# w_ch1's product for pairs of chunks by Strassen's algorithm

## What was changed

Chunk 0 stays a plain product, but by units: unit g holds rows g and g + 8 of the hidden features (two slabs). Chunks 1 to 8 become four pairs of 8 units. For a unit, w_ch1's block (A: two feature halves by two row blocks) and the pair's tokens (B: two feature halves by two chunks) are 2 x 2 blocks, multiplied by the Winograd form of Strassen's algorithm: seven block products P1 to P7 of 6 matmuls each, where the plain product has eight. The sums S1 to S4 of weights and T1 to T4 of tokens are made by GpSimd. Partial sums are made partly by accumulation in PSUM, partly by ScalarE copies to SBUF and VectorE additions. w_ch1 and w_ch2 no longer stay in SBUF: two slots each are loaded, summed and split again for every unit, 40 times. The output of `second` is added to `r_buf` (u itself, which is the residual) in SBUF after every unit. The seven block products and the eight groups of the second product (6 matmuls each) alternate in TensorE's order. The loops over chunks are unrolled.

```diff
+UN = MT // 2
+NPAIR = (NCH - 1) // 2
+LASTU = UN * (NPAIR + 1) - 1
+OP_A11, OP_A12, OP_A22, OP_S1, OP_S3, OP_S2, OP_S4 = range(7)
+OP_A21 = OP_S1
+OP_B11, OP_B21, OP_T1, OP_T4, OP_T2, OP_B22, OP_T3 = range(7)
...
+            def load_w1(g):
+                m, s = g % UN, g % 2
+                if g >= 2:
+                    sp.wait_ge(f1_done.sem, f1_done.done(g - 2))
+                d1 = w_ch1.rearrange("(k p) n -> p k n", p=P)
+                top, low = slice(m * P, (m + 1) * P), slice((m + UN) * P, (m + UN + 1) * P)
+                nc.sync.dma_start(w1_full[:, s, OP_A11:OP_A12 + 1, :].rearrange("p o (k n) -> p (o k) n", k=2),
+                                  d1[:, :, top]).then_inc(ld_w1[s], 16)
+                nc.sync.dma_start(w1_full[:, s, OP_A22, :].rearrange("p (k n) -> p k n", k=2), d1[:, 2:4, low]
+                                  ).then_inc(ld_w1[s], 16)
+                a21 = w1_full[:, s, OP_A21, :] if is_plain(g) else w1_a21[:, s]
+                nc.sync.dma_start(a21.rearrange("p (k n) -> p k n", k=2), d1[:, 0:2, low]).then_inc(ld_w1[s], 16)
+            def load_w2(g):
+                m, s = g % UN, g % 2
+                if g >= 2:
+                    sp.wait_ge(f2_done.sem, sum_n(g - 2, 3 if is_plain(g - 2) else 7))
+                nc.sync.dma_start(w2_full[:, s], w_ch2.rearrange("(r m p) n -> m p r n", r=2, p=P)[m]
+                                  ).then_inc(ld_w2[s], 16)
...
-            def up(c, m, s, first=False):
-                if m == 0:
-                    pe.wait_ge(ubl_ready.sem, ubl_ready.done(c))
-                if m >= 2:
-                    pe.wait_ge(hl_ready.sem, hl_ready.done(c, m - 2))
-                elif not first:
-                    pe.wait_ge(hl_ready.sem, hl_ready.done(c - 1, m + MT - 2))
-                if first:
-                    pe.wait_ge(slabl_ready.sem, m + 1)
-                o = psum[:, 4 + m % 2, :]
...
+            def product(g, a, bo, bank, start):
+                s, o = g % 2, psum[:, bank, :]
+                for kk in range(2):
+                    c = slice(kk * P, (kk + 1) * P)
+                    mm(o, w1_hi[:, s, a, c], ub_hi[:, bo, kk], start=(start and kk == 0), stop=False,
+                       skip_group_check=True)
+                    mm(o, w1_hi[:, s, a, c], ub_lo[:, bo, kk], start=False, stop=False, skip_group_check=True)
+                    r = mm(o, w1_lo[:, s, a, c], ub_hi[:, bo, kk], start=False, stop=(kk == 1), skip_group_check=True)
+                return r
+            def wait_ub(g, op):
+                if in_pair(g) == 0:
+                    pe.wait_ge(ubl_ready[op].sem, ubl_ready[op].done(pair_of(g)))
+            def p1(g):
+                pe.wait_ge(w1la_ready.sem, w1la_ready.done(g))
+                if g == UN:
+                    pe.wait_ge(hl_ready.sem, hid_n(UN - 1, 0))
+                else:
+                    pe.wait_ge(c22_ready.sem, c22_ready.done(g - 1 - UN))
+                wait_ub(g, OP_B11)
+                product(g, OP_A11, OP_B11, X_BANK, True)
+            def p2(g):
+                if in_pair(g) == 2 and pair_of(g) >= 1:
+                    pe.wait_ge(ob_ready.sem, turn_n(pair_of(g) - 1, 7))
+                product(g, OP_A12, OP_B21, Y_BANK2, True).then_inc(c1_done.sem, 1)
+            def p5(g):
+                pe.wait_ge(w1lb_ready.sem, w1lb_ready.done(g - UN))
+                wait_ub(g, OP_T1)
+                product(g, OP_S1, OP_T1, W_BANK, True).then_inc(c5_done.sem, 1)
+            def p4(g):
+                wait_ub(g, OP_T4)
+                product(g, OP_A22, OP_T4, V_BANK2, True).then_inc(c4_done.sem, 1)
+            def p6(g):
+                wait_ub(g, OP_T2)
+                pe.wait_ge(c11_ready.sem, c11_ready.done(g - UN))
+                product(g, OP_S2, OP_T2, X_BANK, False)
+            def p3(g):
+                wait_ub(g, OP_B22)
+                pe.wait_ge(p5_ready.sem, p5_ready.done(g - UN))
+                product(g, OP_S4, OP_B22, W_BANK, False).then_inc(c3_done.sem, 1)
+            def p7(g):
+                wait_ub(g, OP_T3)
+                pe.wait_ge(c12_ready.sem, c12_ready.done(g - UN))
+                product(g, OP_S3, OP_T3, X_BANK, False).then_inc(f1_done.sem, 1)
+            def second(g, f):
+                s, ch, n = g % 2, f // 4, f % 4
+                plain = is_plain(g)
+                if f == 0:
+                    pe.wait_ge(w2l_ready.sem, w2l_ready.done(g))
+                    pe.wait_ge(hl_ready.sem, hid_n(g, 1 if plain else 2))
+                if f == 4:
+                    pe.wait_ge(hl_ready.sem, hid_n(g, 3))
+                if g == 0 and f == 0:
+                    pe.wait_ge(wc_ready.sem, wc_ready.done(B - 1, 3))
+                elif g == UN and f < 4:
+                    pe.wait_ge(ob_ready.sem, turn_n(-1, f))
+                elif not plain:
+                    pe.wait_ge(e_ready.sem, add_n(g, f) - 4)
+                o, wc = psum[:, n, :], slice(n * P, (n + 1) * P)
+                fresh, full = not plain or g == 0, not plain or g == UN - 1
+                for r in range(2):
+                    mm(o, w2_hi[:, s, r, wc], hid_hi[:, s, r, ch], start=(fresh and r == 0), stop=False)
+                    mm(o, w2_hi[:, s, r, wc], hid_lo[:, s, r, ch], start=False, stop=False)
+                    last = mm(o, w2_lo[:, s, r, wc], hid_hi[:, s, r, ch], start=False, stop=(full and r == 1))
+                if full or f == 3:
+                    last.then_inc(f2_done.sem, 1)
...
+            for g in range(1, UN):
+                plain1(g, 0)
+                second(g - 1, 0)
+                second(g - 1, 1)
+                plain1(g, 1)
+                second(g - 1, 2)
+                second(g - 1, 3)
...
+            for g in range(UN + 1, LASTU + 1):
+                turns = in_pair(g) == 1 and pair_of(g) >= 1
+                o = pair_of(g) - 1
+                p1(g)
+                p2(g)
+                second(g - 1, 0)
+                p5(g)
+                second(g - 1, 1)
+                if turns:
+                    turn_out(o, 0, g)
+                p4(g)
+                second(g - 1, 2)
+                if turns:
+                    turn_out(o, 1)
+                p6(g)
+                if turns:
+                    turn_out(o, 2)
+                p3(g)
+                second(g - 1, 3)
+                if turns:
+                    turn_out(o, 3)
+                second(g - 1, 4)
+                if turns:
+                    turn_out(o, 4)
+                second(g - 1, 5)
+                if turns:
+                    turn_out(o, 5)
+                p7(g)
+                second(g - 1, 6)
+                if turns:
+                    turn_out(o, 6)
+                second(g - 1, 7)
+                if turns:
+                    turn_out(o, 7)
+            pe.wait_ge(c22_ready.sem, c22_ready.done(LASTU - UN))
+            for f in range(5):
+                second(LASTU, f)
+            turn_out(NPAIR - 1, 0)
+            turn_out(NPAIR - 1, 1)
+            second(LASTU, 5)
+            turn_out(NPAIR - 1, 2)
+            second(LASTU, 6)
+            turn_out(NPAIR - 1, 3)
+            second(LASTU, 7)
...
+            def w1_h(g):
+                s = g % 2
+                act.wait_ge(ld_w1[s], 48 * (g // 2 + 1))
+                ops = slice(OP_A11, OP_A21 + 1 if is_plain(g) else OP_A22 + 1)
+                copy(w1_hi[:, s, ops], w1_full[:, s, ops]).then_inc(w1ha_ready.sem, 1)
+            def w1_hs(g):
+                act.wait_ge(w1s_ready.sem, w1s_ready.done(g - UN, 3))
+                copy(w1_hi[:, g % 2, OP_S1:], w1_full[:, g % 2, OP_S1:]).then_inc(w1hb_ready.sem, 1)
+            def w2_h(g):
+                act.wait_ge(ld_w2[g % 2], 16 * (g // 2 + 1))
+                copy(w2_hi[:, g % 2], w2_full[:, g % 2]).then_inc(w2h_ready.sem, 1)
...
+            def hid_h(g, t):
+                c = (c11_ready, c12_ready, c21_ready, c22_ready)[t]
+                act.wait_ge(c.sem, c.done(g - UN))
+                nc.scalar.activation(hid_hi[:, g % 2, t // 2, t % 2], hid_full[:, g % 2, t // 2, t % 2], ACT.Relu
+                                     ).then_inc(hh_ready.sem, 1)
+            def p2_copy(g):
+                act.wait_ge(c1_done.sem, c1_done.done(g))
+                copy(hid_full[:, g % 2, 0, 0], psum[:, Y_BANK2, :]).then_inc(p2_ready.sem, 1)
+            def p5_copy(g):
+                act.wait_ge(c5_done.sem, c5_done.done(g - UN))
+                copy(hid_full[:, g % 2, 1, 1], psum[:, W_BANK, :]).then_inc(p5_ready.sem, 1)
+            def p4_copy(g):
+                act.wait_ge(c4_done.sem, c4_done.done(g - UN))
+                copy(hid_full[:, g % 2, 1, 0], psum[:, V_BANK2, :]).then_inc(p4_ready.sem, 1)
+            def p3_copy(g):
+                act.wait_ge(c3_done.sem, c3_done.done(g - UN))
+                copy(hid_full[:, g % 2, 0, 1], psum[:, W_BANK, :]).then_inc(p3_ready.sem, 1)
...
+            ub_h(0, OP_T4)
+            for g in range(UN, LASTU + 1):
```

(332 more changed lines are left out.)

335 lines of the change are left out of this document (201 added, 134 removed).

## The program it belongs to

```python
h = xt @ U @ V
u = x + h.transpose(0, 2, 1)
ch = np.maximum(u @ w_ch1, 0.0) @ w_ch2      # w_ch1 512 x 2048, w_ch2 2048 x 512, float32
return u + ch
```

## Baseline

| | us |
|---|---|
| time, median of 3 runs (1478.71 to 1481.89) | 1480.66 |
| the profiled execution's own time | 1479.1 |
| its span | 1477.1 |
| PE busy | 1433.7 (97%) |
| VectorE (DVE) busy | 648.3 (44%) |
| ScalarE (ACT) busy | 506.7 (34%) |
| GpSimd (POOL) busy | 397.6 (27%) |
| DMA, mean over the span | 50 GB/s |

### Its profile

One profiled execution on the slowest core, in us unless ns is written; L12 is line 12 of the kernel. 1 busy time (PEld: TensorE's weight loads), 2 busy tenths in 40 slices (PEclk: granted clock), 3 DMA queues, 4 the chain that ended last, 5 costly groups with the idle time before them and its releaser, 6 DMA issues.

```text
span 1477.1 us, 20086 instructions
## 1 busy us (share of the span) xinstructions
PE 1433.7 (97%) x7865; PEld 1254.3 (85%) x7865; DVE 648.3 (44%) x1081; ACT 506.7 (34%) x886; POOL 397.6 (27%) x312
## 2 busy tenths in 40 slices
PE   5999999999999999999999999999999999999997
PEld 5898989898989989898888888888888888888886
DVE  6767778586868687754311211112111121211111
ACT  5755555555555555543211111111111111111111
POOL 6673637363635546313001001010100101001010
PEclk9999999999999999999999999999999999999999
DMA  8323131313131322072000000000000000000001
GB/s 223 81 55 87 48 93 44 88 39 74 47 80 44 76 62 53 33 228 89 0 29 29 29 1 29 29 30 29 29 3 26 28 28 28 28 0 28 0 28 29
DMA packets 134313, 74.05 MB, mean 50 GB/s; under 512 B 103104, under 2 KB 119616, under 8 KB 133248
## 3 DMA queue, kind: packets, MB, share of 16 engines
q1 hardware_dynamic: 130240, 72.49, 17.2%
q10 hardware_dynamic: 4032, 0.98, 0.3%
HBM read 54.57 MB, written 18.87 MB: 50 GB/s over the span
## 4 chain that ended last, share of the span: by engine, by line
PE 69%; DVE 16%; POOL 6%; ACT 5%; issue 3%; ACTq 1%; DVEq 0%; POOLq 0%
PE psum L812 9%; PE psum L810 9%; PE psum L902 9%; PE psum L900 9%; PE psum L811 9%; PE psum L901 9%; PE psum L644 5%; POOL us L1333 2%; DVE kmx L1440 2%; DVE g_full L1563 1%; POOL q_full L1306 1%; DVE vn_full L1540 1%; DVE tmp_u L1559 1%; DVE tmp_u L1547 1%; PE psum L632 1%
## 5 line engine op out<-in xcount | busy, mean ns | idle before, releaser
L1649 DVE SCALAR_TENSOR_TENSOR hid_lo<-psum,hid_hi 128x512 fp32r<-128x512 f32 x144 | 99.5, 691 | 617.8 <-ACT hid_hi L1139 617.8
L1139 ACT ACTIVATE hid_hi<-psum 128x512 fp32r<-128x512 f32 x144 | 86.1, 598 | 577.2 <-PE psum L812 577.2
L1425 POOL TENSOR_TENSOR oT<-ub_lo,ub_hi 128x512 f32<-128x512 f32 x36 | 46.2, 1317 | 703.4 <-PE psum L915 700.9
L810 PE MATMUL psum<-ub_hi,slab_hi 128*128 128x512 f32 x576 | 227.3, 395 | 0.0
L900 PE MATMUL psum<-hid_hi,slab_hi 128*128 128x512 f32 x576 | 224.2, 389 | 1.1 <-ACT tmp_u L951 1.1
L812 PE MATMUL psum<-ub_hi,slab_lo 128*128 128x512 f32 x576 | 224.5, 390 | 0.0
L902 PE MATMUL psum<-hid_hi,slab_lo 128*128 128x512 f32 x576 | 224.2, 389 | 0.0
L811 PE MATMUL psum<-ub_lo,slab_hi 128*128 128x512 f32 x576 | 224.2, 389 | 0.0
L901 PE MATMUL psum<-hid_lo,slab_hi 128*128 128x512 f32 x576 | 224.1, 389 | 0.0
L900 PEld LDWEIGHTS psum<-hid_hi,slab_hi 128*128 128x128 f32 x576 | 108.1, 188 | 23.7 <-issue 1.3
L812 PEld LDWEIGHTS psum<-ub_hi,slab_lo 128*128 128x128 f32 x576 | 108.1, 188 | 23.0
(11 more groups left out here) (149 smaller groups left out, 2764.3 us busy)
## 6 DMA issues: line engine op xcount, KB each, us to landing
ub_full<-u_scratch SPq DMA_DIRECT2D x9, 1024.0 KB, 5.6
v_full<-in_v SPq DMA_DIRECT2D x32, 256.0 KB, 2.8
u_scratch<-us SPq DMA_DIRECT2D x32, 256.0 KB, 2.0
slab_full<-in_moe_w_ch SPq DMA_DIRECT2D x32, 256.0 KB, 5.7
out_dram<-obuf SPq DMA_DIRECT2D x8, 1024.0 KB, 3.9
k_full<-in_k SPq DMA_DIRECT2D x62, 128.0 KB, 2.7
q_full<-in_q SPq DMA_DIRECT2D x60, 128.0 KB, 2.7
v_full<-in_v SPq DMA_DIRECT2D x64, 32.0 KB, 2.5
```

Of the source, the lines that this page charges most:

```text
L810: mm(o, slab_hi[m][:, 0, wc], ub_hi[s][:, kk], start=(kk == 0), stop=False)
L1139: nc.scalar.activation(hid_hi[:, m % 2], psum[:, 4 + m % 2, :], ACT.Relu).then_inc(hh_ready.sem, 1)
L1649: ve.scalar_tensor_tensor(out=hid_lo[:, m % 2], in0=psum[:, 4 + m % 2, :], scalar=0.0, in1=hid_hi[:, m % 2].bitcast(F32), op0=ALU.max, op1 ...
```

## Measured

New time over old: 0.9725, so faster.

| | before | after |
|---|---|---|
| time, median (lowest to highest) | 1481.23 us (1478.71 to 1481.89, 4 runs) | 1439.42 us (1437.76 to 1443.71, 4 runs) |
| span of the profiled execution | 1477.1 us | 1435.9 us |
| matmuls | 7865 | 7673 |

The ratio is 0.9725, 95% interval 0.9699 to 0.9752: 2.75% faster. The forecast of 1440 us, 1434 to 1455, holds the time.

The account below looks back on a forecast made before the run. The prediction took TensorE to bound the kernel after the first 700 us or so. Its terms were 1480.7 - 43.6 (192 products fewer) + 2.5 (costs) = 1439.6 us; it predicted 1440 us, between 1434 and 1455.

Parts of the forecast that it names:

- TensorE bounds the pair units, almost no stall: In the pair units TensorE stays full, other engines' work fits, and 192 fewer products save 43.6 us, all on the path.
- The work of the side engines: Per pair unit, beside 20.4 us of TensorE: VectorE 12.2 us, ScalarE 8.1 us, GpSimd 7.1 us; all fit.
- The costs: Outside the steady pair units, at stage changes and the kernel's end: 2.5 us in all, set against the saving.
- the two hand-overs: From batch 7 to the units and from plain units to pairs: 2 us of cost together.
- stores close together: At the kernel's end two 1 MB stores fall close together; priced with the last hidden values at 2 us.
- fewer final additions: At the kernel's end a shorter row of final adds takes 1.5 us off the costs.
- The last hidden values: At the kernel's end they are exposed; priced with the stores at 2 us.
- The strongest way to end slower: One late weight sum holds back ScalarE, VectorE, then P7 every unit; 1.36 us eats the gain; slower had chance 0.05.

## Review

### Why the prediction was right

**The cause of the gain is the 192 matmuls that the seven-product form leaves out, on an engine that bounds the stage.** With P1, one of the seven block products, computed a second time in each of the 32 pair units, which puts exactly 192 matmuls back and nothing else, the kernel took 1483.0 us against 1438.2 us on the same chip: 44.8 us, where 192 matmuls at their spacing of 0.227 us are 43.6 us. That leaves it 0.24% (0.15% to 0.34%) above the kernel before, so nothing else in the change gains on balance; it costs about 4 us.

**"TensorE bounds the pair units, almost no stall": right.** A pair takes 167.35 us in the trace; 720 matmuls at 0.227 us and eight groups of transposes at 0.44 us make 167.0 us. TensorE has no idle time in that window. With the loads, sums and splits of w_ch1 left out for 30 of the 32 pair units a pair took 167.01 us and the kernel 1438.4 us against 1438.2: this work is off the path but for 0.34 us a pair. That small share, four times over, accounts for the 1.4 us by which the four pairs missed the forecast: two chunks took 177.9 us before, so a pair gained 10.55 us and not 10.9. The loads of weights did not hold TensorE either: that run's traffic in a pair was 52 GB/s instead of 76.

**The work of the side engines: right in kind, low in size.** The forecast per unit was 12.2 us for VectorE, 8.1 us for ScalarE and 7.1 us for GpSimd, whose longer operations on the pair's tokens were named but not summed. The trace has 12.8, 8.8 and 10.3 us in the 20.9 us of a unit. The w_ch2 split on VectorE was taken as 1.15 us, half of a 2.29 us operation; it took 1.22 us alone, 1.47 us in the mean and up to 2.8 us beside GpSimd. The sizing took each engine's durations as independent of what the others do, and those of VectorE and GpSimd are not.

**The costs: the sum right, its terms not.** The forecast had 2.5 us of costs beside the gain: 2 us for the two hand-overs, 2 us at the end for stores close together and the last hidden values, less 1.5 us for fewer final additions. From the two traces, counted between the same events:

| part | forecast | measured |
|---|---|---|
| last gate of batch 7 to its last mix | part of +2 | +3.0 us |
| last mix to the last matmul of the second product | -43.6, and part of +2 | -42.15 us |
| from there to the end | +0.5 | -1.75 us |
| all before the last gate | 0 | -0.3 us |
| sum | -41.1 | -41.2 us |

- The hand-overs were sized too low, at 2 us for both. In the first, from batch 7 to the units, GpSimd's splits for the first two units (5.2 us) ran beside VectorE's last gate, whose two operations grew from 0.76 us each to 2.4 and 2.1 us. The stretch from there to the last mix grew by 3.0 us, 2.5 us of it in two new waits of TensorE. With GpSimd made to wait for the second of them the kernel took 1435.6 us, 2.6 us less, and the stretch was back at the 28.1 us of before. The page of the Trainium skill "SBUF — State Buffer", section "SBUF: two separate sides", says that a VectorE operation with two SBUF inputs and a GpSimd operation that reads SBUF take the shared port pair in turn, the one that starts first for its whole length. The traces agree: a VectorE operation of 1.22 us that started 0.02 us behind a GpSimd one of 2.39 us took 3.45 us, and where the VectorE operation started first it kept its 1.22 us and the GpSimd one took 2.87 us, not 2.40.
- The second hand-over, from plain units to pairs, cost 1.1 us of waiting, on the plain chunk's last addition to its output.
- The end got shorter, not longer. From the start of the last matmul of the second product to the end it was 10.85 us before and 9.1 us after. Behind it lies one addition instead of four, and ScalarE and VectorE share the last copies; the two 1 MB stores near each other did not outweigh that. No run takes these three apart. The last hidden values, priced here too, held TensorE for only 0.2 us.

These errors, 2.45 us too little for the first two parts and 2.25 us too much for the end, cancelled. That the sum came within 0.1 us is chance; that it lies near 41 us is not.

**The strongest way to end slower did not come, but it is real, and was priced too low.** It said that fixed orders on three engines could make TensorE wait in each unit, 1.36 us a unit being enough to eat the gain and 1.7 us giving 1492 us. These two figures leave out the forecast's own 2.5 us of costs: with them 1.28 us is enough, and 1.7 us gives 1494 us. The order as written leaves about 1.2 us: in one unit the second addition behind P7 (the unit's last block product) ended at 1163.6 us and the first matmul of the next unit started at 1164.9 us, straight behind the matmul before it. With two output additions of VectorE put ahead of those behind P7, and nothing else changed, TensorE waited 2.07 us at the start of 27 of the 32 units and the kernel took 1551.2 us. A wait cost more than its own length. Behind 18 of the 27 the granted clock fell to its lower level, 1.2 GHz (0.50 in a window there), for six to eight matmuls 0.43 us apart instead of 0.227 us, and the unit grew by 3.9 to 4.2 us. Behind the other 9 the clock stayed and the unit grew by 2.3 us. The forecast counted a stall at its own length. On average these cost about 1.6 times that, so about 0.8 us of stall a unit might have eaten the gain, if shorter stalls cost alike; none of that length was tried. Why the clock fell behind some of these waits and not behind others, all 2.07 us long or nearly so, stays open.

### What to carry to other kernels

Fewer matmuls are paid back at their full spacing only if the stage stays bound by TensorE. So sum the new work of each other engine per period, and then look for the chain that closes a buffer before its next use, and put independent matmuls over it. In a sum of VectorE work, count an operation with both inputs in SBUF as its own time plus what is left of the GpSimd operation that already runs when it starts; if it starts first, the GpSimd operation pays. Where such a VectorE operation lies on the path, let GpSimd wait until it is done. A change at the seam of two stages is worth a look of its own: one wait there was worth 2.6 us, a sixteenth of the whole gain.

### What the runs showed that was not expected

- A wait of TensorE of 2.07 us, once in a unit of a stream that is otherwise full, was followed in 18 of 27 cases by six to eight matmuls 0.43 us apart, at a granted clock of 0.50; in the other 9 the clock stayed at 1.00. The granted clock of 100 us stretches was 0.93 to 0.95, where the kernel before and the changed one have 1.00.
- VectorE operations with both inputs in SBUF took longer by nearly the rest of the GpSimd operation that ran when they started: 0.76 us became 2.42 us, 1.22 us became 3.45 us. VectorE additions with one input in PSUM kept 0.69 us in the mean beside the same GpSimd load (192 of them).
- Taking work away from GpSimd made VectorE's split slower, from 1.47 to 1.96 us in the mean, because what was left of GpSimd's work moved onto it in time.
